# Six of eight experts ordered on chip by size, with a second, 192-column loop of TensorE passes

## What was changed

- On chip, experts 2 to 7 are ordered so that those with over 192 rows come first; experts 0 and 1 keep their places. TensorE's passes become two loops: one at the width by the fullest expert (now also over experts 0 and 1), and one of 192 columns for the rest.
- The list of passes beyond the eighth moves from VectorE to GpSimd; the order of experts is made on VectorE, and those who read the table wait for both.
- At the border, VectorE computes the last tile's places for GpSimd, and the border's matmuls and copies are ordered by halves.
- At the start, the first tile's q and k come in two halves, the second tile's load no longer waits for them, and the gate's weights and the capacity come within the constants.

```diff
@@ -40,7 +40,8 @@
 STEPS2 = F2 // PART
 WIDE = 256
 NARROW = (176, 192, 200, 208, 216, 224, 240)
-WIDTH_ORDER = (4, 3, 5, 2, 6, 1, 7, 0)
+SMALL = 192
+WIDTH_ORDER = (12, 11, 13, 10, 14, 4, 3, 5, 2, 6, 1, 7, 0)
@@ -74,13 +75,16 @@
 C_WIDTH = C_TOKEN + TILES
 C_PAIR = C_WIDTH + len(NARROW)
 C_PLACE = C_PAIR + 2 * TILES
-C_COLS = C_PLACE + TILES
+C_GATE = C_PLACE + TILES
+C_CAP = C_GATE + DC * EXPERTS
+C_SMALL = C_CAP + 1
+C_COLS = C_SMALL + EXPERTS
 ABSENT = 4096
 ROUND = 3.0 * 2 ** 22
...
-def constants():
+def constants(w_gate, capacity):
...
                  axis=2).reshape(PART, -1),
         np.tile(ROUND + np.arange(TILES), (PART, 1)),
     ]
-    return np.concatenate(parts, axis=1).astype(np.float32)
+    parts = [part.astype(np.float32) for part in parts]
+    gate = w_gate.reshape(DC, PART, EXPERTS).transpose(1, 0, 2).reshape(PART, DC * EXPERTS)
+    limits = np.tile(np.where(np.arange(EXPERTS) < 2, -1, SMALL).astype(np.float32), (PART, 1))
+    return np.concatenate(parts + [gate, np.tile(capacity.view(np.float32), (PART, 1)), limits], axis=1)
 
 
@@ -358,8 +380,14 @@
                 if t >= LOADS:
                     sp.wait_ge(y_done, t - LOADS + 1)
                 if t < EARLY:
-                    sp.dma_start(loaded(t)[:, 0:2, :].rearrange("p s n -> p (s n)"), qkv[t, :, 0:2 * DM]
-                                 ).then_inc(qk_in[t], 16)
+                    if t == 0:
+                        for i in range(2):
+                            cs = slice(DM // 2 * i, DM // 2 * (i + 1))
+                            sp.dma_start(loaded(t)[:, 0:2, cs], qkv[t, :, 0:2 * DM].rearrange("p (s n) -> p s n", s=2)[:, :, cs]
+                                         ).then_inc(first_in[i], 16)
+                    else:
+                        sp.dma_start(loaded(t)[:, 0:2, :].rearrange("p s n -> p (s n)"), qkv[t, :, 0:2 * DM]
+                                     ).then_inc(second_in, 16)
                     if t == 1:
                         sp.dma_start(ct[:, C_BEFORE:], consts[:, C_BEFORE:]).then_inc(consts_in, 16)
                         sp.dma_start(decay_of(0), decay).then_inc(decay_in, 16)
@@ -381,8 +409,6 @@
                 sp.dma_start(token_rows[PART * t:PART * (t + 1), :], x_wt[:, t % 4, :]).then_inc(rows_out[t % 4], 16)
 
             for t in range(TILES):
-                if t == 1:
-                    sp.wait_ge(qk_in[0], 16)
@@ -402,7 +428,7 @@
             for u in range(UNITS):
                 sp.wait_ge(lo_done, 2 * u + 2)
@@ -465,19 +491,24 @@
                 if t >= MARKS:
                     pool.wait_ge(ids_done, t - MARKS + 1)
                 at = pos[:, t:t + 1]
-                link(nc.gpsimd.tensor_scalar(part_of[:], at, -(PART - 1) / 2, 1 / PART, ALU.add, ALU.mult))
-                link(nc.gpsimd.tensor_scalar(rounded[:], part_of[:], ROUND, None, ALU.add))
...
+                if t == TILES - 1:
+                    pool.wait_ge(last_placed, 1)
+                    under, tokens = last_below, last_token
+                else:
+                    link(nc.gpsimd.tensor_scalar(part_of[:], at, -(PART - 1) / 2, 1 / PART, ALU.add, ALU.mult))
+                    link(nc.gpsimd.tensor_scalar(rounded[:], part_of[:], ROUND, None, ALU.add))
+                    nc.gpsimd.tensor_scalar(below[:], rounded[:], -ROUND, -float(PART), ALU.add, ALU.mult)
+                    link(nc.gpsimd.tensor_scalar(whole[:], ct[:, C_PLACE:C_PLACE + TILES], rounded[:, 0:1], None,
+                                                 ALU.is_equal))
+                    pair = ct[:, C_PAIR + 2 * t:C_PAIR + 2 * t + 2]
+                    link(nc.gpsimd.tensor_tensor(token_at[:], whole[:].unsqueeze(2).to_broadcast([PART, TILES, 2]),
+                                                 pair.unsqueeze(1).to_broadcast([PART, TILES, 2]), ALU.mult))
+                nc.gpsimd.tensor_scalar(low_mark[:, t % MARKS, :], columns_sb[:, 0:PART], under[:, 0:1], at,
                                         ALU.subtract, ALU.is_equal).then_inc(marked, 1)
                 shape = [PART, EXPERTS, 2 * TILES]
                 nc.gpsimd.tensor_tensor(by_expert[:, t % MARKS, :, :], onehot[:, t, :].unsqueeze(2).to_broadcast(shape),
-                                        token_at[:].rearrange("p a n -> p (a n)").unsqueeze(1).to_broadcast(shape),
+                                        tokens[:].rearrange("p a n -> p (a n)").unsqueeze(1).to_broadcast(shape),
                                         ALU.mult).then_inc(marked, 1)
 
             for t in range(TILES):
@@ -524,6 +555,38 @@
                     nc.gpsimd.tensor_scalar(low_sorted[:, t, :], columns_sb[:, 0:PART], part_below[:, t:t + 1],
                                             compact[:, t:t + 1], ALU.subtract, ALU.is_equal).then_inc(sort_marked, 1)
 
+            def list_passes():
+
+                ends = run[:, 3, 0, ZP:]
+                first_rows = run[:, 3, 2, ZP + EXPERTS - 1:]
+                pass_no = ct[:, C_PASS:C_PASS + MORE]
+                shape = [PART, MORE, EXPERTS]
+                pool.wait_ge(counted, 1)
+                link(nc.gpsimd.tensor_tensor(past[:], pass_no.unsqueeze(2).to_broadcast(shape),
+                                             ends.unsqueeze(1).to_broadcast(shape), ALU.subtract))
+                link(nc.gpsimd.tensor_scalar(past[:], past[:], 0.0, None, ALU.is_ge))
+                for i, row in enumerate((5, 0)):
+                    nc.gpsimd.tensor_tensor(picks[:, i, :, :], past[:], run[:, 0, row, ZP:].unsqueeze(1).to_broadcast(shape),
+                                            ALU.mult)
+                link(nc.gpsimd.tensor_tensor(past_sum[:], past[:, :, 0:4], past[:, :, 4:8], ALU.add))
+                for half in (4, 2, 1):
+                    if half < 4:
+                        nc.gpsimd.tensor_tensor(past_sum[:, :, 0:half], past_sum[:, :, 0:half],
+                                                past_sum[:, :, half:2 * half], ALU.add)
+                    link(nc.gpsimd.tensor_tensor(picks[:, :, :, 0:half], picks[:, :, :, 0:half],
+                                                 picks[:, :, :, half:2 * half], ALU.add))
+                nc.gpsimd.tensor_scalar(passes[:, 1:2], ends[:, EXPERTS - 1:], EXPERTS - 1.0, None, ALU.add)
+                nc.gpsimd.tensor_scalar(passes[:, 3:4], ends[:, EXPERTS - 1:], EXPERTS - 2.0, None, ALU.add)
+                nc.gpsimd.tensor_scalar(e_row[:], past_sum[:, :, 0], EXPERTS - 1.0, float(TILES), ALU.min, ALU.mult)
+                nc.gpsimd.tensor_scalar(table[:, EXPERTS:, 0], past_sum[:, :, 0], EXPERTS - 1.0, None, ALU.min)
+                nc.gpsimd.tensor_scalar(col0[:], picks[:, 0, :, 0], first_rows[:, 0:1], -float(WIDE), ALU.add, ALU.add)
+                link(nc.gpsimd.tensor_tensor(d0[:], pass_no, picks[:, 1, :, 0], ALU.subtract))
+                nc.gpsimd.tensor_scalar(d_row[:], d0[:], 1.0, float(WIDE // PART), ALU.add, ALU.mult)
+                link(nc.gpsimd.tensor_scalar(d_col[:], d0[:], 1.0, float(WIDE), ALU.add, ALU.mult))
+                nc.gpsimd.tensor_tensor(starts[:, 0, :], d_row[:], e_row[:], ALU.add)
+                link(nc.gpsimd.tensor_tensor(starts[:, 1, :], d_col[:], col0[:], ALU.add))
+                nc.gpsimd.tensor_copy(table[:, EXPERTS:, 1:3], starts[:].rearrange("p s n -> p n s")).then_inc(table_done, 1)
+
@@ -547,7 +610,8 @@
             nc.gpsimd.tensor_copy(pick[:], id_table[:, TILES:TILES + WIDE // PART]).then_inc(pick_copied, 1)
             pool.wait_ge(pick_copied, 1)
             gather_rows(token_rows, pick, last_row)
-            pool.wait_ge(table_done, 1)
+            list_passes()
...
             n_more = pool.value_load(passes[0:1, 1:2], min_val=EXPERTS - 1, max_val=MOST - 1)
@@ -577,8 +641,6 @@
         @block.scalar
         def _(act):
             act.dma_start(ct[:, 0:C_BEFORE], consts[:, 0:C_BEFORE]).then_inc(masks_in, 16)
-            act.dma_start(gate_w[:], w_gate.rearrange("(c p) e -> p c e", p=PART)).then_inc(gate_in, 16)
@@ -628,11 +690,6 @@
             copy_lT(TILES - 1)
             weigh_rows(TILES - 2)
             softmax_sum(TILES - 1)
-            weigh_rows(TILES - 1)
-
-            act.wait_ge(class_done, 1)
...
             def copy_xT(p1, i):
                 act.wait_ge(half_done, 2 * p1 + i + 1)
                 nc.scalar.copy(x_two[:, 2 * i:2 * i + 2, 0, :],
...
                 return last
 
+            act.wait_ge(xT_done, TILES)
             clear_tails(up_ps).then_inc(tails_cleared, 1)
+            weigh_rows(TILES - 1)
             copy_xT(0, 0)
             copy_xT(0, 1)
+            act.wait_ge(class_done, 1)
+            n_pass = act.value_load(passes[0:1, 0:1], min_val=EXPERTS, max_val=MOST)
             act.wait_ge(id_table_done, 1)
             clear_tails(acc_ps).then_inc(acc_read, 4)
             with act.Fori(0, n_pass) as p:
@@ -683,7 +744,7 @@
                         copy_xT(p + 1, 0)
                         copy_xT(p + 1, 1)
                     if f == STEPS1 - 2:
```

(163 more changed lines are left out.)

55 lines of the change are left out of this document (17 added, 38 removed).

## What the kernel has to compute

```python
def _attn_ref(q, k, v):               # q, k, v: 2 x 8 x 768 x 64
    ...
    for t in range(S):
        state = gamma[None, :, None, None] * state + np.einsum('bhd,bhe->bhde', k[:, :, t], v[:, :, t])
        y[:, :, t] = scale * np.einsum('bhd,bhde->bhe', q[:, :, t], state)

def _moe_ref(x, w_gate, w1, w2, capacity):      # x: 1536 x 512, w1: 8 x 512 x 1024, w2: 8 x 1024 x 512
    logits = x @ w_gate
    expert_idx = np.argmax(logits, axis=1)
    ...                                         # softmax weight gate_w, rows of each expert up to capacity (384)
    h = np.maximum(np.einsum('ecd,edf->ecf', disp, w1), 0.0)
    y = np.einsum('ecf,efd->ecd', h, w2)
    ...                                         # out[i] = gate_w[i] * y[expert_idx[i], pos[i]]

def _moe2_ref(x, w_in, w_out):                  # w_in: 512 x 2048
    h = x @ w_in
    g = h * (1.0 / (1.0 + np.exp(-h)))
    return (g @ w_out).astype(np.float32)
```

## Where the time went without the edit

| what | value |
|---|---|
| measured time, median of 3 | 517.14 us (516.9 to 519.01) |
| profiled execution, its own time | 518.25 us |
| its span in the trace | 516.4 us |
| TensorE busy | 497.3 us (96%) |
| VectorE busy | 330.5 us (64%) |
| ScalarE busy | 266.7 us (52%) |
| GpSimd busy | 114.3 us (22%) |
| expert products, high weights (line 1224) | 128x432, 256 up and 256 down |
| expert products, low weights (line 1225) | 128x216, 256 up and 256 down |

### One profiled run, no edit

The page is one execution under the profiler, slowest core; times in us unless marked ns, Lnnn a source line. Parts: engine busy times, 40 slices in busy tenths (PEclk is TensorE's granted clock), DMA queues, the critical chain, the costliest instruction groups (busy, mean ns, idle before and its releaser), DMA issues.

```text
span 516.4 us, 9231 instructions
## 1 busy us (share of the span) xinstructions
PE 497.3 (96%) x3188; PEld 427.2 (83%) x3188; DVE 330.5 (64%) x687; ACT 266.7 (52%) x565; POOL 114.3 (22%) x197
## 2 busy tenths in 40 slices
PE   5899989899999999999999999999999999999995
PEld 4687679799999999999788888888888888888884
DVE  3997879799898999998654344354345346335431
ACT  1334546778888788788543343353343334334220
POOL 1988670210201202189300000030000003000002
PEclk9999999899999999999999999999999999999999
DMA  7989566366665655755422222352222334200002
GB/s 240 399 273 395 201 226 235 136 249 221 234 209 224 254 185 201 250 190 207 155 91 83 81 82 86 117 189 97 82 81 82 105 141 162 83 0 1 0 0 83
DMA packets 15488, 81.78 MB, mean 158 GB/s; under 512 B 2933, under 2 KB 3317, under 8 KB 7008
## 3 DMA queue, kind: packets, MB, share of 16 engines
q1 hardware_dynamic: 12240, 75.02, 40.9%
q0 software_dynamic: 2400, 6.20, 3.2%
q10 hardware_dynamic: 816, 0.12, 0.2%
HBM read 76.71 MB, written 6.29 MB: 161 GB/s over the span
## 4 chain that ended last, share of the span: by engine, by line
PE 86%; DVE 5%; issue 3%; POOL 3%; DMA 1%; ACT 0%; POOLq 0%; DVEq 0%; SPq 0%; ACTq 0%
PE up_ps L1224 10%; PE acc_ps L1224 9%; PE up_ps L1217 9%; PE up_ps L1219 9%; PE up_ps L1218 9%; PE acc_ps L1217 8%; PE acc_ps L1218 8%; PE acc_ps L1219 8%; PE acc_ps L1225 4%; PE up_ps L1225 4%; PE sc_ps L1041 2%; DVE w_lo L849 2%; PE y_ps L1085 1%; PE tp_ps L1209 1%; DMA tile_in<-qkv 1%
## 5 line engine op out<-in xcount | busy, mean ns | idle before, releaser
L1015 DVE TENSOR_TENSOR act_out<-up_ps,act_out 128x512 f32<-128x512 f32 x48 | 33.2, 692 | 138.9 <-ACT act_out L709 138.9
L709 ACT ACTIVATE act_out<-up_ps 128x512 f32<-128x512 f32 x48 | 28.7, 598 | 156.7 <-PE up_ps L1219 156.7
L1224 PE MATMUL acc_ps<-h_two,w_hi 128*128 128x432 f32 x256 | 83.4, 377 | 2.0 <-DVE h_two L965 1.9
L1224 PE MATMUL up_ps<-x_two,w_hi 128*128 128x432 f32 x256 | 83.3, 376 | 0.3 <-issue 0.3
L849 DVE TENSOR_TENSOR w_lo<-stage,w_hi 128x512 fp32r<-128x512 f32 x116 | 80.1, 691 | 0.0
L670 ACT CAST w_hi<-stage 128x512 fp32r<-128x512 f32 x128 | 77.1, 614 | 0.0
L1217 PE MATMUL up_ps<-mid_hi,w_lo 128*128 128x512 f32 x192 | 76.2, 397 | 0.4 <-DVE h_two L1020 0.4
L1219 PE MATMUL up_ps<-mid_hi,w_hi 128*128 128x512 f32 x192 | 76.4, 398 | 0.0
L1218 PE MATMUL up_ps<-mid_lo,w_hi 128*128 128x512 f32 x192 | 76.2, 397 | 0.0
L1218 PE MATMUL acc_ps<-w_lo,h_two 128*128 128x512 f32 x192 | 75.6, 394 | 0.0
L1217 PE MATMUL acc_ps<-w_hi,h_two 128*128 128x512 f32 x192 | 75.5, 393 | 0.0
(11 more groups left out here) (162 smaller groups left out, 757.9 us busy)
## 6 DMA issues: line engine op xcount, KB each, us to landing
stage<-experts SPq DMA_DIRECT2D x32, 1024.0 KB, 4.8
stage<-dense SPq DMA_DIRECT2D x24, 1024.0 KB, 4.8
tile_in<-qkv SPq DMA_DIRECT2D x7, 1024.0 KB, 8.3
stage<-qkv SPq DMA_DIRECT2D x3, 1024.0 KB, 9.1
token_rows<-x_wt SPq DMA_DIRECT2D x12, 256.0 KB, 7.9
tile_in<-qkv SPq DMA_DIRECT2D x4, 512.0 KB, 5.0
rows<-token_rows,pick POOLq DMA_INDIRECT x18, 5.0
out_sb<-decay SPq DMA_DIRECT2D x1, 256.0 KB, 5.2
```

The lines of the kernel that those rows point to most:

```text
L709: nc.scalar.activation(act_out[:, g % 2, :], up_ps[:, g % 2, :], ACT.Sigmoid).then_inc(sig_done, 1)
L1015: nc.vector.tensor_tensor(act_out[:, g % 2, :], up_ps[:, g % 2, :], act_out[:, g % 2, :], ALU.mult).then_inc(silu_done, 1)
L1224: mm(halves[:, :, 0:width], hi, two[:, :, 0:width], start=first, stop=False, skip_group_check=True)
```

## Measured

The edit hardly moved the run time (+0.4%).

The changed kernel takes 519.12 us (median of 19 executions, 516.66 to 522.39) against 517.29 us before (19, 516.51 to 520.07). The ratio is 1.004 with a 95% interval from 1.0025 to 1.0054. The forecast was 512.0 us, with a range of 508.6 to 515.4 us.

A forecast was written before the change was run, and what follows sets the result against it. The prediction took TensorE as the limit in the expert passes, with VectorE right behind. Gains of 3.6 + 1.0 + 0.3 + 0.3 = 5.2 us gave 512.0 us, range 508.6 to 515.4.

The forecast's parts named there:

- TensorE bounds the wide pass, and the pair of matmuls shrinks by 0.022 us, all of it in the wide matmul: Expert passes: TensorE busy all 20.00 us of a window; only the wide matmul shrinks, 0.022 us a pair, 1.4 us a pass.
- Three narrow passes: Expert passes: of the six experts other than 0 and 1, about half at or below 192 rows; 3.6 us together.
- Each narrow pass gives 1.2 us, as VectorE's 19.2 us is the next bound: Narrow expert passes: VectorE's work stays 256 columns wide, about 19.2 us of a 20.6 us pass, limiting the gain to 1.2 us.
- Moving the list off VectorE returns 0.3 us: First expert pass, starved with TensorE busy 6.05 of 8.00 us: taking the list off VectorE may return 0.3 us.
- The start gives 1 us, since TensorE's second tile waits for a load that came 5.04 us after the previous work: Kernel start: issuing the load that TensorE's second tile waits for earlier should give about 1 us.
- The border gives 0.3 us, GpSimd's shorter part less VectorE's longer one: Border before the first expert matmul: GpSimd's part shortens, VectorE gets last places and count of large experts; 0.3 us gained.
- The slower side: GpSimd's late list delays VectorE: 4 us lost in first pass, 2 us at border, few narrow passes; 520 us; slower 0.05.

## Looking back

### Why the prediction was wrong

**The main cause of the 0.4% is the list of passes beyond the eighth, made on GpSimd.** No expert needs it for this input, but VectorE, ScalarE and SyncE wait for it in the first expert pass. With the order, count and list added alone to the kernel before, the time was 1.0076 of before (522.1 us); with the same kernel and the list left out, 1.0002 (518.0 us). In the whole change, leaving the list out moved the ratio from 1.004 to 0.9978.

How it costs shows in two lines of GpSimd's timeline in the changed kernel, the first and the last operation of the list:

```profile
83.53 0.29 POOL L565 TENSOR_TENSOR past<-ct,run 128x64 f32<-128x64 f32 x1 [6.36 <-DVEq L987]
...
92.97 0.54 POOL L588 CAST table<-starts 128x16 int32<-128x16 f32 x1
```

It begins when VectorE has counted, at 83.53 us, and ends at 93.51 us. Only then can VectorE read the pass numbers: the reads end at 95.06 us, the sum of the last step starts at 95.47 us and its last difference at 96.38 us. Without the list the reads run mostly under VectorE's last instruction on weights. The end of the first pass has no other work for TensorE, so its wait there was 2.47 us with the list and 1.00 us without, in the whole change. After the wait with the list the granted clock was 0.57 for 4 us; without it, it stayed at 1.00.

Two stretches of the first pass carry this. From VectorE's first operation of the count to the start of its last difference it is 14.34 us with the list and 13.44 us without, 0.90 us. Of these 0.63 us lie at the reads; the other 0.27 us lie ahead of them, where some of VectorE's instructions themselves are longer while GpSimd works (two of the ordering take 0.29 and 0.24 us, and 0.17 us each without the list). From that difference to the transposes of the second pass it is 17.22 us against 15.64 us, 1.58 us, which goes with the clock; (1 - 0.57) x 4 = 1.7 us is the estimate from the clock alone. Together they make 2.5 us, and the medians over their own runs of the kernel before differ by (519.12 - 517.29) - (517.25 - 517.99) = 2.6 us. The agreement is of single traces with medians, so the split is an estimate, and the same two traces differ by another 0.56 us in the first pass before the list begins. That leaving the list out takes the loss away is measured. A list made on VectorE beside the order was not run.

The clock's part is not fixed. It fell behind this wait in all five traces with the list on GpSimd, in two of four with the list on VectorE (the kernel before is one of the two), and in neither of the two without a list. The Trainium skill (TensorE: Matmul & The Clock Gate, Part 1: The HAM clock gate) says that the throttled state is the default and that activity releases it. The trace agrees in so far as the clock fell behind TensorE's longer waits, at 0.57 behind 2.47 us; behind 1.80 us the runs show both outcomes.

Step by step:

- *TensorE bounds the wide pass, and the pair of matmuls shrinks by 0.022 us, all of it in the wide matmul.* Right in its size, 0.287 us a pair instead of 0.308 us, but by luck: both matmuls shrank. The narrow one starts 0.199 us after the wide one instead of 0.209 us, and the next wide one 0.087 us after the narrow one instead of 0.098 us (means of over 170 pairs).
- *Three narrow passes.* Right, as a guess: nothing read beforehand showed how many experts are small.
- *Each narrow pass gives 1.2 us, as VectorE's 19.2 us is the next bound.* This step failed, and it was the largest term, 3.6 us. Busy time was taken for the length of VectorE's loop. The busy time was read rightly, 19.29 us in a narrow pass, but the loop also holds 1.1 us in which VectorE isn't busy: 0.48 us of waiting for ScalarE before the last difference, and further stops, among them at the reads of the column and the sums that leave the accumulators. With these it is 20.38 us long, against 20.66 us of a wide pass, so 0.28 us is all that a narrower matmul can free. The first narrow pass gave 0.8 us, which is put down here to a lead of VectorE from the wide passes. Three passes of 192 columns in the kernel before, with the columns beyond them left out, gave 0.9991 (0.997 to 1.0011). With VectorE's and ScalarE's steps cut from 256 to 216 columns, the narrow pass fell from 20.38 to 19.66 us, which shows that the element-wise work held it. Part of the gain goes back at the start of the dense layer, where TensorE came 0.71 us later.
- *Moving the list off VectorE returns 0.3 us.* This step failed in its sign, and it is the one that made the kernel slower. GpSimd took 10.0 us for what had cost VectorE two stops of 0.97 and 0.96 us, and those who need the numbers wait for its end: 0.9 us later on VectorE, and 2.6 us in the medians with the clock that fell behind it. VectorE's place was filled by the ordering anyway: with the list left out, the order alone is at 1.0002. The Trainium skill (GPSIMD Engine Reference, section Engine selection) sends element-wise work to VectorE and calls GpSimd about twice as slow with two inputs. The direction agrees; here a list of the same kind took five times as long, 10.0 against 1.93 us, in a chain of small operations.
- *The start gives 1 us, since TensorE's second tile waits for a load that came 5.04 us after the previous work.* This step failed: the start alone gave 1.0006 (0.9982 to 1.0029). The 5.04 us are a wait of GpSimd, not of TensorE. TensorE's first matmuls did start 1.28 us earlier in the changed kernel (4.04 against 5.32 us), but the next ones wait 1.95 us for GpSimd's decayed values and start at 8.11 us, against 7.85 us before.
- *The border gives 0.3 us, GpSimd's shorter part less VectorE's longer one.* Alone, without the count of large experts, it gave 0.9979 (0.9963 to 0.9994), about 1.1 us. In the whole change that gain isn't seen: GpSimd's last mark ends at 70.19 us, but TensorE stands still for 2.06 us until 72.96 us, since the numbers that it must read are ready at 70.76 us only. The first expert matmul comes 0.38 us later than before.
- *The slower side.* The scenario named, a late list on GpSimd for which VectorE waits in the first pass, is what happened. Its time of 520 us is near the 519.12 us measured, but its terms aren't: it had 4 us lost in the first pass and 2 us at the border with few narrow passes, where the traces show 1.83 us, 0.38 us and three narrow passes. "Slower" was given a chance of 5% and "within 0.5%", where the result lies, one of 13%, and the sum credited the same move with a gain.

The parts, each measured on the kernel before, are -0.09% for the narrow passes, -0.21% for the border, +0.06% for the start and +0.76% for the order with its list. They make +0.52%, against +0.40% measured (0.25 to 0.54). Each part has an interval of about 0.2% to either side, so the sum is no proof that they are independent, and the border's gain, which the order takes back, shows that they aren't all.

What stays open: why filler transposes in the gap before the first pass, which kept the clock up there in the trace, went with a median of 521.5 us. So what the low clock from 74 to 78 us costs the changed kernel is known from traces only: from the first expert matmul to VectorE's count it is 8.46 us, against 7.56 us before and 7.55 us with the fillers, 0.9 us. It isn't needed for the sign: the changed kernel without the list has a granted clock of 0.67 there and is at 0.9978.

### What to carry to other kernels

An engine's busy share doesn't tell how long its loop is: add its waits within the loop before it is called a bound, and take the gap to the next bound from that. Work moved to an idle engine is free only if nobody waits for its end, so follow the semaphore to the first reader. Reading a rare-case table only where the rare case is taken would avoid the wait; that was not tried here. Two changes that gain or lose at the same wait don't add up: ask which one ends last with both in. Where a pass ends with nothing else for TensorE to do, one microsecond of lateness may cost more than itself, as the clock can fall behind it.

### What the runs showed of the hardware

- GpSimd needed 10.0 us for a chain of 21 instructions on 1 to 64 elements per partition, about 0.5 us each with their links, while the 14 instructions of VectorE's list in the kernel before took 1.93 us, 0.14 us each.
- VectorE's own small instructions were longer beside that chain: two of the ordering, on 16 elements, took 0.29 and 0.24 us in the changed kernel and 0.17 us each without the list.
- TensorE's reads of three numbers before the first pass went with a stop of 2.06 us in the changed kernel, and two reads on VectorE took 1.5 us where it could read without other work (95.00 to 96.52 us, with the order and its list alone).
- The granted clock fell behind a wait of TensorE of 1.80 us in one profile of the first pass (0.57 from 95 to 99 us in the kernel before) and stayed at 1.00 behind the same 1.80 us in another (the kernel before with three narrow passes); the same code took 38.19 and 36.63 us. After 3.58 us of waiting it was 0.53 for 6 us; after 1.59 and 1.00 us it stayed up.
- Matmuls of 192 columns in a pair with one of 384 start every 0.287 us, where 216 and 432 need 0.308 us: 11% fewer columns gave 7% less time.
